# Moving the MLP buffers' addresses, loading un earlier, taking the k maxima pairwise and staging the DFT tables

**Profiler page.** One profiled execution on the slowest core, in us unless ns is written; L12 is line 12 of the kernel. 1 busy time (PEld: TensorE's weight loads), 2 busy tenths in 40 slices (PEclk: granted clock), 3 DMA queues, 4 the chain that ended last, 5 costly groups with the idle time before them and its releaser, 6 DMA issues.

```text
span 1697.2 us, 25783 instructions
## 1 busy us (share of the span) xinstructions
PE 1607.4 (95%) x9776; PEld 1426.8 (84%) x9776; DVE 792.5 (47%) x1353; ACT 488.1 (29%) x916; POOL 343.0 (20%) x213
## 2 busy tenths in 40 slices
PE   3799999999999999999979999999999999999998
PEld 3698989898989898999968888888888888888887
DVE  6866676757585855488753312122222222221211
ACT  3444444444444443344422111111111111111110
POOL 2242323233232323677612000000000000000000
PEclk8899999999999999999989999999999999999999
DMA  7432323141404001366561110102020202020100
GB/s 156 125 97 57 85 56 91 48 99 40 108 31 111 28 28 49 128 234 200 189 203 43 50 38 13 62 0 74 0 74 0 74 0 74 0 74 0 49 1 25
DMA packets 163933, 119.48 MB, mean 70 GB/s; under 512 B 119141, under 2 KB 136742, under 8 KB 161830
## 3 DMA queue, kind: packets, MB, share of 16 engines
q1 hardware_dynamic: 163878, 118.74, 23.9%
HBM read 80.96 MB, written 37.75 MB: 70 GB/s over the span
## 4 chain that ended last, share of the span: by engine, by line
PE 74%; DVE 12%; issue 5%; ACT 4%; DMA 3%; SPq 0%; POOL 0%; DVEq 0%; ACTq 0%
PE bank L311 23%; PE bank L313 23%; PE bank L312 23%; DMA x2T<-x_scratch 2%; DVE sq_lo L1215 2%; DVE sq L1221 2%; PE bank L658 2%; DVE kmix L1182 1%; ACT kn L881 1%; DVE qmax L1108 1%; PE bank L764 1%; DVE kvn L1102 1%; PE bank L647 1%; ACT relu L929 1%; PE bank L754 1%
## 5 line engine op out<-in xcount | busy, mean ns | idle before, releaser
L1416 DVE SCALAR_TENSOR_TENSOR h_lo<-bank,h_hi 128x512 fp32r<-128x512 f32 x144 | 99.6, 691 | 581.5 <-ACT h_hi L1042 581.5
L1042 ACT ACTIVATE h_hi<-bank 128x512 fp32r<-128x512 f32 x144 | 86.1, 598 | 675.4 <-PE bank L313 675.4
L311 PE MATMUL bank<-unT_hi,w_hi 128*128 128x512 f32 x576 | 227.3, 395 | 1.7 <-DVE unT_lo L1366 1.7
L312 PE MATMUL bank<-unT_lo,w_hi 128*128 128x512 f32 x576 | 227.4, 395 | 0.0
L313 PE MATMUL bank<-unT_hi,w_lo 128*128 128x512 f32 x576 | 227.0, 394 | 0.0
L311 PE MATMUL bank<-sq_hi,wv_hi 128*128 128x288 f32 x512 | 161.6, 316 | 27.0 <-DVE sq_lo L1215 25.5
L311 PE MATMUL bank<-xk_hi,wk_hi 128*128 128x288 f32 x512 | 158.9, 310 | 2.5 <-DVE sq L1221 1.4
L312 PE MATMUL bank<-xk_lo,wk_hi 128*128 128x288 f32 x512 | 153.2, 299 | 0.0
L313 PE MATMUL bank<-xk_hi,wk_lo 128*128 128x288 f32 x512 | 153.1, 299 | 0.0
L313 PE MATMUL bank<-sq_hi,wv_lo 128*128 128x288 f32 x512 | 152.0, 297 | 0.0
L312 PE MATMUL bank<-sq_lo,wv_hi 128*128 128x288 f32 x512 | 152.0, 297 | 0.0
(11 more groups left out here) (168 smaller groups left out, 3678.9 us busy)
## 6 DMA issues: line engine op xcount, KB each, us to landing
kn<-in_k SPq DMA_DIRECT2D x64, 144.0 KB, 3.1
qn<-in_q SPq DMA_DIRECT2D x64, 144.0 KB, 3.3
vn<-in_v SPq DMA_DIRECT2D x64, 144.0 KB, 3.6
x_scratch<-x2o SPq DMA_DIRECT2D x64, 144.0 KB, 2.0
x2f_scratch<-x2f SPq DMA_DIRECT2D x32, 288.0 KB, 2.6
x2fT<-x2f_scratch SPq DMA_DIRECT2D x8, 1152.0 KB, 6.7
x2T<-x_scratch SPq DMA_DIRECT2D x8, 1152.0 KB, 7.2
u_scratch<-ub SPq DMA_DIRECT2D x48, 192.0 KB, 2.4
```

The costliest lines, as they stand in the source:

```text
L311: nc.tensor.matmul(out_, l_hi, r_hi, start=first, stop=False)
L312: nc.tensor.matmul(out_, l_hi, r_lo, start=False, stop=False)
L1042: act.activation(h_hi[:, f % RING], bank[4 + f % 2][:], ACT.Relu).then_inc(h_hi_done, 1)
L1416: dve.scalar_tensor_tensor(out=h_lo[:, f % RING], in0=bank[4 + f % 2][:], scalar=0.0, in1=h_hi[:, f % RING].bitcast(F32), op0=ALU.max, op1 ...
```

**Old kernel.**

| What | Value |
|---|---|
| Time, median of 3 runs | 1699.22 us (1696.65 to 1700.9) |
| Profiled execution: its own time | 1699.29 us |
| Profiled execution: span | 1697.2 us |
| TensorE (PE) busy | 1607.4 us, 95% |
| VectorE (DVE) busy | 792.5 us, 47% |
| ScalarE (ACT) busy | 488.1 us, 29% |
| GpSimd (POOL) busy | 343.0 us, 20% |
| Chain that ended last | PE 74%, DVE 12%, issue 5%, ACT 4%, DMA 3% |

**Computes.**

```python
def _attn_ref(q, k, v):                       # (8, 8, 576, 64) each
    q_s = np.exp(q - np.max(q, axis=-1, keepdims=True))
    q_s = q_s / (np.sum(q_s, axis=-1, keepdims=True) + 1e-09)
    k_s = np.exp(k - np.max(k, axis=2, keepdims=True))
    k_s = k_s / (np.sum(k_s, axis=2, keepdims=True) + 1e-09)
    kv = np.einsum('bhsd,bhse->bhde', k_s, v)
    return np.einsum('bhsd,bhde->bhse', q_s, kv)

def _moe_ref(x, mu_k, mu_r, w_k, w_v, w_r):   # x (8, 576, 512), w_k (512, 1024)
    xk = mu_k * x + (1.0 - mu_k) * x_prev     # x_prev: x shifted by one token
    xr = mu_r * x + (1.0 - mu_r) * x_prev
    k = np.maximum(xk @ w_k, 0.0)
    v = k * k @ w_v
    return (1.0 / (1.0 + np.exp(-(xr @ w_r)))) * v

def _moe2_ref(x, w_ch1, w_ch2):               # w_ch1 (512, 2048), w_ch2 (2048, 512)
    mixed = np.real(np.fft.fft(np.fft.fft(x, axis=1), axis=2))
    u = x + mixed
    mu = np.mean(u, axis=-1, keepdims=True)
    var = np.mean((u - mu) ** 2, axis=-1, keepdims=True)
    un = (u - mu) / np.sqrt(var + 1e-06)
    return u + np.maximum(un @ w_ch1, 0.0) @ w_ch2
```

**Change tried.** The k maxima of six token groups are taken by three `tensor_tensor` maxima over halves instead of one `tensor_reduce`. The first ten tables of the Fourier stage are loaded into eight buffers of their own and two old ones, ahead of the last stores of stage one, and are split in the first half of the last batch; GpSimd folds batch 0 right after its share of them. `load_un(0)` goes out after the first of the six stores of Fourier batch 6 instead of after the last. The loads of the MLP weights are cut into other groups. Padding is resized, so that the buffers of the MLP stand at other addresses: counted from `w1` in units of 2048 bytes, `un` and `unT` stood 128 bytes off, `w2c` 128, and `h` and `ures` 320; now `un` and `w2c` stand 0 off, `unT` 160, and `h` and `ures` 96. The diff, cut where it only declares semaphores or repeats an index:

```diff
@@ -108,7 +108,7 @@
     raw.close()
     xr_lo, xk_hi, xk_lo = (sb(one, n, [P, 2, NC, HALF], F32R) for n in ("xr_lo", "xk_hi", "xk_lo"))
     sq_hi, sq_lo = (sb(one, n, [P, RING, HALF], F32R) for n in ("sq_hi", "sq_lo"))
-    kpm = kmix[:].rearrange("p c n -> p (c n)")[0:TOK, 0:D]
+    kpm = kmix[:].rearrange("p c n -> p (c n)")[0:TOK, 0:2 * D].rearrange("p (t n) -> p t n", t=2)
     one.close()
 
 
@@ -118,12 +118,17 @@
     NA = 4
     w2a_hi, w2a_lo = (sb(root, f"w2a_{x}", [P, NA, D], F32R) for x in ("hi", "lo"))
     two = ExitStack()
+    ND = 8
     feat_hi, feat_lo = (sb(two, f"feat_{x}", [P, 2, 2, YN], F32R) for x in ("hi", "lo"))
     seq_hi, seq_lo = (sb(two, f"seq_{x}", [QT + 1, CLS, 2, HALF], F32R) for x in ("hi", "lo"))
+    seq_pad = sb(two, "seq_pad", [P, 480])
     x2fT = sb(two, "x2fT", [P, NC, S])
+    tables_at = ExitStack()
+    stage_dft = sb(tables_at, "stage_dft", [P, ND, HALF])
+    tables_at.close()
     fold = sb(two, "fold", [P, NC, S + 1])
     ed = sb(two, "ed", [P, 2, NC, HALF + 1])
-    kmix_end = sb(two, "kmix_end", [P, 1548])
+    kmix_end = sb(two, "kmix_end", [P, 1068])
     x2T = sb(two, "x2T", [P, NC, S])
     ub = sb(two, "ub", [TOK, NU, D])
     x2f_end = sb(two, "x2f_end", [P, 348])
@@ -138,14 +143,16 @@
     NM = 6
     NL = 12
     w2b_hi, w2b_lo = (sb(root, f"w2b_{x}", [P, NM, D], F32R) for x in ("hi", "lo"))
-    seq_end = sb(root, "seq_end", [P, 544])
+    seq_end = sb(root, "seq_end", [P, 1024])
     un = sb(root, "un", [P, NJ, D])
+    un_end = sb(root, "un_end", [P, 40])
     unT_hi, unT_lo = (sb(root, f"unT_{x}", [P, NC, BLK], F32R) for x in ("hi", "lo"))
+    unT_end = sb(root, "unT_end", [P, 472])
     wide = ExitStack()
     late = sb(wide, "late", [P, NL, CH])
     wide.close()
     w2c_hi, w2c_lo = (sb(root, f"w2c_{x}", [P, NH - NA - NM, D], F32R) for x in ("hi", "lo"))
-    ub_end = sb(root, "ub_end", [P, 560])
+    ub_end = sb(root, "ub_end", [P, 24])
     h_hi, h_lo = (sb(root, f"h_{x}", [P, RING, BLK], F32R) for x in ("hi", "lo"))
     ures = sb(root, "ures", [P, NJ, D])
     ob = sb(root, "ob", [P, 2, D])
@@ -203,6 +210,9 @@
     SLOTS = 2 + NS
     slot_of = [n if n < SLOTS else n % 2 for n in range(ALL_READY)]
     slot_of[SLOTS:K_READY] = [0, 1, 5, 6, 1]
+    for n in range(V_READY, DFT_READY):
+        i = n - V_READY
+        slot_of[n] = i - ND if ND <= i < ND + 2 else SLOTS + NL + i % (ND + 2)
     for n in range(IN_FOURIER + 2, LATE_USED):
         slot_of[n] = SLOTS + (n - IN_FOURIER - 2) % NL
     before = [max([m for m in range(n) if slot_of[m] == slot_of[n]], default=None) for n in range(ALL_READY)]
...
@@ -336,10 +348,8 @@
         return bank[(6, 7, 2, 3)[j] if isinstance(n, int) and n == 0 else 6 + j % 2]
 
     def dft_chunks(h, f):
-        if h == 0:
-            return range(V_READY + f - 1, V_READY + f) if f else range(0)
-        at = V_READY + NF - 1 + 2 * f
-        return range(at, min(at + 2, DFT_READY))
+        at = V_READY + 2 * (f - 1)
+        return range(at, min(at + 2, DFT_READY)) if h == 0 and f else range(0)
 
     def y_bank(i):
         return bank[(6, 7, 0, 1)[i % 4]]
@@ -496,20 +506,20 @@
             sp.dma_start(x2fT[:], x2f_dram[b]).then_inc(x2fT_in, DMA)
 
         def batch(b, load):
+            if isinstance(b, int) and b == B - 1:
+                wait_full(sp, use(b - 1, "xT", 7))
+                for n in range(V_READY, V_READY + ND + 2):
+                    chunk_load(sp, n)
+                load_x2fT(0)
             if not (isinstance(b, int) and b == 0):
                 store_x2(b - 1, 1)
             if load:
                 wait_full(sp, use(b, "kv", 1))
                 load_k(b + 2)
             if isinstance(b, int) and b == B - 1:
-                for n in range(V_READY, V_READY + NF + 1):
+                for n in range(V_READY + ND + 2, DFT_READY):
                     chunk_load(sp, n)
-                wait_full(sp, use(b - 1, "xT", 7))
-                load_x2fT(0)
             store_x2(b, 0)
-            if isinstance(b, int) and b == B - 1:
-                for n in range(V_READY + NF + 1, DFT_READY):
-                    chunk_load(sp, n)
             if load:
                 load_v(b + 2)
                 wait_full(sp, use(b, "qT", 5))
@@ -548,10 +558,15 @@
             if last:
                 sp.wait_ge(even_ready, 2 * B)
                 sp.wait_ge(odd_ready, 2 * B)
-                for n in range(IN_FOURIER + 2, IN_FOURIER + 6):
+                for n in range(IN_FOURIER + 2, IN_FOURIER + 4):
                     chunk_load(sp, n)
             for q in range(NT):
                 store_u(b, q)
+                if q == 0 and b == B - 2:
+                    all_stored(sp, 1)
+                    sp.wait_ge(sum_done, B)
+                    sp.wait_ge(diff_done2, B)
+                    load_un(0)
                 if q == 1 and 1 <= b <= IN_FOURIER - DFT_READY:
                     chunk_load(sp, DFT_READY + b + 1)
                 if not last and q == 3:
@@ -559,13 +574,8 @@
                     load_x2T(b + 1)
                 if last and q == 4:
                     sp.wait_ge(x_full, NT * B)
-                    for n in range(IN_FOURIER + 6, IN_FOURIER + 11):
+                    for n in range(IN_FOURIER + 4, IN_FOURIER + 9):
                         chunk_load(sp, n)
-            if b == B - 2:
-                all_stored(sp, 1)
-                sp.wait_ge(sum_done, B)
-                sp.wait_ge(diff_done2, B)
-                load_un(0)
 
         for b in range(B):
             fourier(b, b == B - 1)
@@ -582,7 +592,7 @@
         sp.wait_ge(pq_full, NT * B)
         load_ures(0)
         all_stored(sp, B)
-        for n in range(IN_FOURIER + 11, IN_FOURIER + 14):
+        for n in range(IN_FOURIER + 9, IN_FOURIER + 14):
             chunk_load(sp, n)
         sp.wait_ge(unT_full, NJ)
         load_un(1)
...
@@ -1056,20 +1067,27 @@
 
     @block.vector
     def _(dve):
+        def k_pair_max(at, hs, wait_for, done):
+            def of(ts):
+                return kn[:, ts, hs, :].rearrange("p t h d -> p t (h d)")
+
+            dve.tensor_tensor(kpm[:, :, at], of(slice(0, 2)), of(slice(2, 4)), ALU.max).then_inc(kpm_step, 1)
+            dve.wait_ge(kpm_step, wait_for + 1)
+            dve.tensor_tensor(kpm[:, :, at], kpm[:, :, at], of(slice(4, 6)), ALU.max).then_inc(kpm_step, 1)
+            dve.wait_ge(kpm_step, wait_for + 2)
+            dve.tensor_tensor(kpm[:, 0, at], kpm[:, 0, at], kpm[:, 1, at], ALU.max).then_inc(done, 1)
+
         def k_part_max(b):
             if isinstance(b, int) and b == 0:
                 dve.wait_ge(k_first_in, DMA * H // 2)
-                dve.tensor_reduce(kpm[:, 0:D // 2], kn[:, :, 0:H // 2].rearrange("p t h d -> p (h d) t"), AX.X, ALU.max)
+                k_pair_max(slice(0, D // 2), slice(0, H // 2), 0, kpm_step)
                 dve.wait_ge(k_in, DMA * H // 2)
-                dve.tensor_reduce(kpm[:, D // 2:D], kn[:, :, H // 2:H].rearrange("p t h d -> p (h d) t"), AX.X,
-                                  ALU.max).then_inc(kpm_ready, 1)
+                k_pair_max(slice(D // 2, D), slice(H // 2, H), 3, kpm_ready)
                 return
             dve.wait_ge(k_in, (DMA * H) * b + DMA * H // 2)
-            if not (isinstance(b, int) and b == 0):
-                dve.wait_ge(xk_hi_done, 2 * b - 1)
-                dve.wait_ge(xk_lo_done, 2 * b - 1)
-            dve.tensor_reduce(kpm, kn[:].rearrange("p t h d -> p (h d) t"), AX.X,
-                              ALU.max).then_inc(kpm_ready, 1)
+            dve.wait_ge(xk_hi_done, 2 * b - 1)
+            dve.wait_ge(xk_lo_done, 2 * b - 1)
+            k_pair_max(slice(0, D), slice(0, H), 2 * b + 3, kpm_ready)
 
         def k_max(b):
             u = att_use(b, "kmaxT")
...
@@ -1475,10 +1493,20 @@
                 q_sub(b + 1, 1)
             mixed_lo_k(b, 1)
             if not beside:
-                for n in range(V_READY, V_READY + NF - 1):
+                for n in range(V_READY, DFT_READY):
                     if n % 2:
                         chunk_lo(n)
+                fold_first()
             second_half(b, beside)
+
+        def fold_first():
+            pool.wait_ge(kmix_ready, 2 * B)
+            pool.memset(ed[:, :, :, HALF:HALF + 1], 0.0)
+            for g in range(2):
+                fold_tokens(pool, 0, g)
+            chunks_ready(pool, DFT_READY)
+            for c in range(CLS):
+                fold_class(pool, 0, c)
 
         def second_half(b, beside):
             fold_features(2 * b)
@@ -1527,13 +1555,6 @@
                 for c in range(CLS):
                     fold_lo(b + 1, c)
 
-        pool.wait_ge(kmix_ready, 2 * B)
-        pool.wait_ge(xr_lo_done, 2 * B)
-        pool.memset(ed[:, :, :, HALF:HALF + 1], 0.0)
-        for g in range(2):
-            fold_tokens(pool, 0, g)
-        for c in range(CLS):
-            fold_class(pool, 0, c)
         wait_full(pool, last_use("gate1", 3))
         for c in range(CLS):
             fold_lo(0, c)
```

(15 more changed lines are left out.)

**Estimate beforehand.** The prediction took TensorE, busy for 95% of the span, as the bound. Its terms summed as 11.3 + 10.5 + 3 + 8 = 33 us, so 1699 - 33 = 1666 us, range 1648 to 1687.

**Effect.** The kernel needs nearly the same time, 0.19% less.

The changed kernel took 1696.62 us (median of 18 runs, 1693.62 to 1700.15), the kernel before 1699.12 us (18 runs). The ratio is 0.9981 with a 95% interval of 0.9972 to 0.9990, so the gain of about 3 us is small but clear of the noise. The profiled execution of the changed kernel was its slowest one (1700.15 us, span 1698.3 us), so the two traces are compared by stretches, and the kernels by their ratios.

A forecast was written before the change was run, and what follows sets the result against it.

The forecast's parts named there:

- four gains: Whole kernel: earlier un load 11.3, k maxima 10.5, staged tables and folding 3, MLP addresses 8; together 33 us.
- The sign of the sum: Whole kernel: the change makes it faster, by 33 us; chances faster 0.92, same 0.03, slower 0.05.
- Loading un earlier: Fourier batch 6: load after the first store, about 9 us earlier, removes TensorE's wait behind VectorE; 11.3 us with clock.
- 3 us for the clock: At TensorE's 8.3 us stall behind VectorE: the clock drop there goes too; 3 us, an estimate.
- Pairwise k maxima: Seven batches and the start: maxima take about 3.2 us, not 5.6; 9 of 12 us waits plus 1.5 at start.
- Staged tables and earlier folding: Turn from stage one to the Fourier stage: shorter, though TensorE has only a few microseconds of gaps; 3 us.
- Addresses: MLP: new weight-to-moving-operand distances bring slow matmuls from 232.5 towards 228 ns; 8 us counted of 12, direction open.
- The strongest case against the forecast: MLP: new distances are worse, every matmul takes 243 ns or more (+37 us), about 1704 us; slower had chance 0.05.

**Why the prediction was wrong.**

The forecast was 1666 us, range 1648 to 1687, as a sum of four gains worth 33 us. The kernel took 1696.62 us. The sign of the sum was right, but two of the four terms came out as losses, so the right sign owes something to luck. The main cause of the small gain is that GpSimd's early folding of Fourier batch 0 and the new buffer addresses took back about 16 us of what the early load of un, the pairwise maxima and the staged tables brought: with the folding back in its old place the kernel took 1685.29 us, 10.0 us less by the ratios, and with only the old addresses put back 1691.0 us, 5.6 us less. Each of the differences from ratios below is uncertain by 2.5 to 3.6 us.

- **Loading un earlier: forecast 11.3 us, measured 7.1 us.** The mechanism was right. TensorE's wait of 8.3 us behind VectorE went, and it came back as 8.0 us when the load was put back behind the last store. The forecast added 3 us for the clock. The granted clock did stand at 0.50 from 855 to 860 us behind this wait, before and with the load put back. With the early load it stayed at 1.00 in five traces, but fell to 0.67 in the changed kernel's own trace. The term was mis-sized by about 4 us; how much of that is the clock is open.

- **Pairwise k maxima: forecast 10.5 us, measured 9.3 us.** The gain held, but the cost of the maxima did not. They were put at 3.2 us from a `tensor_tensor` over 1152 elements (1.35 us; in proportion that gives 3.0 us), and took 4.56 us beside GpSimd's x2f sums. Both engines were slowed: an x2f sum of 0.81 us took 1.79 us there, and a maximum over 1024 elements about 1.7 us, against 1.21 us in the first batch. So VectorE was freed for 1.05 us a batch, not 2.4. The forecast took 9 us out of the 12.0 us of waits in the batches and 1.5 us at the start. The waits in the batches fell to 3.7 us and the first one from 12.4 to 11.6 us, so 9.1 us in all: less time freed than forecast brought nearly the forecast gain.

- **Staged tables and earlier folding: forecast a gain of 3 us, measured a loss of 7 to 9 us.** Here the mechanism failed. That earlier folding shortens the turn from stage one to the Fourier stage took the folding as free and put the cost for VectorE at nothing. With the tables staged but the folding in its old place, the stretch from the last batch's first gate to the first Fourier matmul was 66.5 us, against 69.2 us before: a gain of 2.7 us in one trace each, close to the 3 us of the forecast. With the folding moved ahead it was 78.0 us. Six GpSimd instructions over operands in SBUF, 10.3 us in a row, held up one VectorE subtraction with two inputs in SBUF: 9.22 us instead of 0.46 us. TensorE waited 7.5 us for it, and its granted clock fell to 0.50, the lower level, and was back at 1.00 within 8 us of the end of the wait; by the windows that cost about another 2.8 us, an estimate. The Trainium skill ("SBUF — State Buffer", "Who interferes with whom") says that a VectorE instruction with two SBUF inputs contends with a GpSimd instruction that reads SBUF, and that issue order decides who blocks. The trace agrees that one engine held the other up: 9.22 us against 0.46 us. The Trainium skill ("SBUF — State Buffer", "SBUF: two separate sides") has whichever starts first hold the shared ports "for the whole instruction". By that rule a wait for one folding instruction (up to 2.66 us) could have been foreseen, not 9 us: the subtraction was issued during the first of six instructions and ended 0.32 us after the last, so it was not let in between them. The trace before had a warning too: one such subtraction of 2.90 us beside a GpSimd subtraction of 2.85 us.

- **Addresses: forecast a gain of 8 us, measured a loss of 5.6 us.** This is the largest miss, 13.6 us. The reading behind it was right: equal matmuls followed each other after 228 or 232.5 ns in the rows used (229.4 and 232.6 ns over five blocks), depending on which buffers they read, and addresses were the cause. What failed is counting on 8 us while the direction was called open. No row showed what the new offsets of 160 and 96 bytes would give; they gave 233.3 and 233.6 ns on average, and the faster products with w2c were lost. The same kernel with unT, w2c and h all on the 2048-byte grid of w1 had 226.7 to 226.9 ns on average, blocks of 88.87 us in place of 91.37, and a time of 1672.03 us in one execution. With that grid as a whole moved by 128 bytes the block was 88.83 us and the time 1670.86 us, again in one, so the offset between the buffers counts and not the place of the grid. The strongest case against the forecast named the right danger (worse distances), but at 243 ns or more; the mean over all products rose from 232.0 to 233.4 ns.

The measured terms add up: 7.1 + 9.3 + 2.7 - 10.0 - 5.6 = 3.5 us, against 3.2 us by the ratio of the changed kernel (0.0019 times 1699). With 2.5 to 3.6 us of uncertainty on each of four terms, and 2.7 us read from one trace each, so close an agreement is luck.

**What to carry to other kernels.**

Before work moves to GpSimd, or earlier on it, look at what VectorE does in that stretch: a VectorE instruction with two SBUF inputs on TensorE's path can wait for a whole run of GpSimd instructions (here six), not just for one. Where TensorE is the bound and its matmuls stand close behind each other, measure the distance from start to start; if equal matmuls differ by which buffers they read, try weight and moving buffers at equal offsets in a 2048-byte grid. Here that took no more than a change of padding, and by the length of a block it was worth 22.5 us over the addresses of the changed kernel and 17.6 us (nine times 1.96) over the old ones. A sum of several gains needs each direction shown by a row, or the range must hold the case in which the unproven ones turn round.

**What the runs showed that was not expected.**

- In a stream of 128x128 by 512-column fp32r matmuls at full clock, the distance from start to start hangs on the offsets of the buffers to each other: 226.7 to 226.9 ns on average with all on one 2048-byte grid, 233.3 and 233.6 ns with unT 160 and h 96 bytes off it, and 229.4 to 232.8 ns by buffer at the mixed offsets before (128 and 320 bytes), where single distances from 225 to 241 ns repeat from block to block. The Trainium skill ("SBUF — State Buffer", "Who interferes with whom") gives TensorE two independent read ports, for weights and for the moving operand, and says that it waits for no other engine; the pace here changed with where its own two operands lie, from 226.7 to 233.3 ns for the products with unT, and the measurement decides. Why is open.
- GpSimd's folding kept a VectorE subtraction out for six instructions in a row, 9.22 to 9.29 us in all six traces with the early folding. In other places the two engines alternated: three VectorE maxima went beside GpSimd's x2f sums (1.79 us for a sum of 0.81). Even the same folding let the same kind of subtraction in when it stood in its old place with the tables staged: issued when the second of four folding instructions had just begun, the subtraction took 1.62 us and ended while GpSimd was in the third. So the kind of instruction alone does not decide between alternating and keeping out; what does is open.
